# Other places modulo 256 bytes for the operands of two chains of fp32 matmuls

**Profile.** The page is one execution under the profiler, slowest core; times in us unless marked ns, Lnnn a source line. Parts: engine busy times, 40 slices in busy tenths (PEclk is TensorE's granted clock), DMA queues, the critical chain, the costliest instruction groups (busy, mean ns, idle before and its releaser), DMA issues.

```text
span 2040.2 us, 40259 instructions
## 1 busy us (share of the span) xinstructions
PE 2004.2 (98%) x16048; PEld 1670.1 (82%) x16048; DVE 1353.9 (66%) x2123; ACT 791.5 (39%) x1454; POOL 600.2 (29%) x873
## 2 busy tenths in 40 slices
PE   7899999999999999999999999999999999999999
PEld 5699999999887778787878888888877888888887
DVE  4677777773686777786686556655667565566556
ACT  4555555553434333333433333333334333333332
POOL 2376776770574776770030000000020000000000
PEclk9999999999999999999999999999999999999999
DMA  9443343331266677774434444343444344444432
GB/s 220 96 125 108 112 125 110 107 100 29 97 246 231 233 255 256 250 264 167 174 124 160 148 156 157 129 173 132 155 142 134 132 165 157 148 153 137 162 134 94
DMA packets 118521, 316.11 MB, mean 155 GB/s; under 512 B 11856, under 2 KB 45552, under 8 KB 118336
## 3 DMA queue, kind: packets, MB, share of 16 engines
q1 hardware_dynamic: 102432, 259.07, 39.4%
q0 software_dynamic: 14944, 53.68, 7.6%
q10 hardware_dynamic: 960, 0.79, 0.2%
HBM read 239.87 MB, written 71.27 MB: 153 GB/s over the span
## 4 chain that ended last, share of the span: by engine, by line
PE 92%; DVE 4%; issue 2%; ACT 1%; DMA 0%; SPq 0%; POOL 0%; DVEq 0%; ACTq 0%
PE ps L1604 23%; PE ps L1606 23%; PE ps L1605 23%; PE ps L1408 5%; PE ps L1409 4%; PE ps L1410 4%; PE ps L1481 3%; PE ps L1431 2%; PE ps L1520 1%; PE ps L1522 1%; DVE xs_lo L1106 1%; DVE tb L1294 1%; DVE tb L1331 1%; PE ps L1503 1%; PE ps L1443 0%
## 5 line engine op out<-in xcount | busy, mean ns | idle before, releaser
L1021 ACT ACTIVATE h_hi<-tb 128x512 fp32r<-128x512 f32 x378 | 239.0, 632 | 609.7 <-DVE tb L1331 570.5
L1606 PE MATMUL ps<-h_hi,w 128*128 128x512 f32 x1152 | 455.2, 395 | 0.0
L1604 PE MATMUL ps<-h_hi,w 128*128 128x512 f32 x1152 | 453.5, 394 | 0.4 <-DVE h_lo L1299 0.3
L1605 PE MATMUL ps<-h_lo,w 128*128 128x512 f32 x1152 | 451.8, 392 | 0.0
L821 ACT ACTIVATE tb<-ps 128x512 f32<-128x512 f32 x378 | 224.7, 594 | 348.6 <-PE ps L1606 343.2
L1299 DVE SCALAR_TENSOR_TENSOR h_lo<-tb,h_hi 128x512 fp32r<-128x512 f32 x382 | 272.0, 738 | 83.9 <-ACT h_hi L1021 81.0
L1294 DVE TENSOR_TENSOR tb<-ps,tb 128x512 f32<-128x512 f32 x252 | 172.8, 686 | 181.0 <-PE ps L1606 180.4
L1290 DVE TENSOR_TENSOR tb<-tb,ps 128x512 f32<-128x512 f32 x252 | 172.2, 685 | 179.2 <-PE ps L1606 178.8
L1331 DVE SCALAR_TENSOR_TENSOR tb<-tb,Pb 128x512 f32<-128x512 f32 x348 | 258.2, 742 | 25.0 <-DVE tb L1294 0.9
L1604 PEld LDWEIGHTS ps<-h_hi,w 128*128 128x128 f32 x1152 | 216.5, 188 | 51.8 <-issue 3.3
L1605 PEld LDWEIGHTS ps<-h_lo,w 128*128 128x128 f32 x1152 | 216.4, 188 | 49.9
(11 more groups left out here) (158 smaller groups left out, 3278.7 us busy)
## 6 DMA issues: line engine op xcount, KB each, us to landing
early<-w_rows SPq DMA_DIRECT2D x63, 1024.0 KB, 5.5
late<-w_rows SPq DMA_DIRECT2D x63, 896.0 KB, 5.2
w<-w_rows SPq DMA_DIRECT2D x128, 384.0 KB, 4.4
w_rows<-batch POOLq DMA_DIRECT2D x105, 384.0 KB, 3.4
w_rows<-w SPq DMA_DIRECT2D x64, 384.0 KB, 3.5
Pb<-p_rows SPq DMA_DIRECT2D x24, 512.0 KB, 6.1
w_raw<-w POOLq DMA_DIRECT2D x16, 576.0 KB, 6.2
w_raw<-w SPq DMA_DIRECT2D x16, 576.0 KB, 5.8
```

Of the source, the lines that this page charges most:

```text
L1021: nc.scalar.activation(h_hi[:, slot_of(G, b), :], tb[:, t_of(G, b), :], ACT.Relu).then_inc(h_hi_made, 1)
L1604: mm(o, w_hi, x_hi, start=start, stop=False, skip_group_check=True)
L1605: mm(o, w_hi, x_lo, start=False, stop=False, skip_group_check=True)
L1606: return mm(o, w_lo, x_hi, start=False, stop=stop, skip_group_check=True)
```

**Old kernel.**

- median of 3 runs: 2042.37 us (2037.97 to 2042.39)
- profiled execution: 2041.97 us, span 2040.2 us, granted clock 0.998
- TensorE matmul busy: 2004.2 us (98%), 16048 matmuls
- TensorE weight load busy: 1670.1 us (82%)
- VectorE / ScalarE / GpSimd busy: 1353.9 / 791.5 / 600.2 us
- chain that ended last: PE 92%, DVE 4%, issue 2%, ACT 1%

**Task.**

```python
def _moe_ref(x, w1, w2, w3, w_out):            # x: 3072 x 384, hidden 1024
    a = x @ w1
    b = x @ w2
    h = a * b @ w3
    return (h @ w_out).astype(np.float32)

def _moe2_ref(x, w_gate, w1, w2):              # 8 experts, D = 384, F = 1024
    ...                                        # P = exp(logits), then 8 rounds of
    ...                                        # row and column normalization
    out = np.zeros((N, D), dtype=np.float32)
    for e in range(E):
        h = np.maximum(x @ w1[e], 0.0)
        ye = h @ w2[e]
        out += P[:, e:e + 1] * ye
    return out.astype(np.float32)
```

**Patch.** The offsets are taken modulo 256 in place of 128. In the first mixture streamed tiles are put at 32 and weights at 0; in the second mixture weights are put at 0, and the streamed tiles get four unused elements (16 bytes) in front of a buffer at 32, which puts their data at 48. Each of the four buffers xs_hi, xs_lo, h_hi, h_lo gets its place by itself. No instruction, wait or transfer is added or removed.

```diff
-        LINE = 128
-        MOVING1, WEIGHTS1, MOVING, WEIGHTS = 64, 32, 32, 96
+        LINE = 256
+        MOVING1, WEIGHTS1, MOVING, WEIGHTS = 32, 0, 32, 0
+        SHIFT = 4
+        shifted = lambda t: t[:, SHIFT:].rearrange("p (i n) -> p i n", n=TW)
         behind = lambda at, by: (at - by + LINE - 1) // LINE * LINE + by
...
         spot[0] = behind(spot[0], MOVING)
-        xs_hi = sbs("xs_hi", [P, NP, TW], f32r)
-        xs_at = spot[0]
-        xs_lo = sbs("xs_lo", [P, NP, TW], f32r)
-        xs_sum = sb("xs_sum", [P, NP, TW], at=xs_at)
+        xs_hi = shifted(sbs("xs_hi", [P, SHIFT + NP * TW], f32r))
+        xs_at = spot[0] = behind(spot[0], MOVING)
+        xs_lo = shifted(sbs("xs_lo", [P, SHIFT + NP * TW], f32r))
+        xs_sum = shifted(sb("xs_sum", [P, SHIFT + NP * TW], at=xs_at))
...
         spot = [behind(wab_at, MOVING)]
-        h_hi = sbs("h_hi", [P, 6, TW], f32r)
-        h_lo = sbs("h_lo", [P, 6, TW], f32r)
+        h_hi = shifted(sbs("h_hi", [P, SHIFT + 6 * TW], f32r))
+        spot[0] = behind(spot[0], MOVING)
+        h_lo = shifted(sbs("h_lo", [P, SHIFT + 6 * TW], f32r))
```

**Predicted.** TensorE, busy 398.99 of 400 us, was taken to set the end. Savings of 4 us (first mixture) and 14 us (second) make 18 us, of which two thirds were counted on: 2030 us, range 2012 to 2050.

**Outcome.** The kernel now needs 0.54% more time.

The changed kernel takes 2052.94 us (median of 9 runs, 2044.92 to 2055.28) against 2041.44 us (9 runs, 2036.90 to 2044.99) for the kernel before in the same rounds: ratio 1.0054, 95% interval 1.0042 to 1.0067. It is slower by half a per cent. The profiled execution has a span of 2050.0 us against 2040.2.

The account below looks back on a forecast made before the run.

Parts of the forecast that it names:

- What bounds the kernel: From 1400 to 1800 us TensorE is busy 398.99 of 400 us; only 17 ns of each 230.3 ns pitch can move.
- First mixture, 4 us saved: Up and down projection: 864 matmuls each with x1 save 2.3 ns apiece, if the pitch difference belongs to the places.
- Second mixture, 14 us saved: Weights at 0 cover two 256-byte lines, not three; all pitches fall to 228.0 ns, 2.3 ns x 6,290 matmuls.
- The way to the other side, 2054 us: Second mixture: tiles 16 bytes off cost one more fetch per matmul, pitch 232.3 ns, about 2054 us; slower had chance 0.20.
- That the other engines' writes into shifted tiles have slack: VectorE's and ScalarE's writes into shifted tiles were said to have slack nearly everywhere; no size given.

**Why the prediction was wrong.**

Forecast was 2030 us (2012 to 2050) with 57% for faster; the kernel took 2052.94 us, 0.5% more than before.

The main cause: the pitch of back-to-back 512-column matmuls (the distance of two starts) depends on where the streamed tile and the weights lie relative to each other modulo 256 bytes, and the change took the second mixture from a mix of pitches of 226 to 236 ns, mean 230.66, to a layout (streamed tile at 48, weights at 0) that has two paces, 230.0 and 233.3 ns, and mostly falls into the slower. The mean became 232.59 ns, and over 6,240 matmuls that is 12.5 us. Chains of 48 such matmuls, with nothing else running, had the pace 233.3 ns in 27 of 32 starts and 230.0 in five, each held to the end of its chain.

**What bounds the kernel.** I said that TensorE, at full granted clock and busy 398.99 of 400 us, sets the end, and that only the 17 ns between the pitch of 230.3 ns and the 213.3 ns of the columns could move. That was right in the main. The medians follow the mean pitch of 512 columns: 2055.2 us at 233.29 ns with the streamed tiles at 32 and weights at 0, 2032.6 at 229.05 with them 64 apart, 2021.7 at 227.17 with both at the same place. The waits moved as well: the pitches that have one in them sum to 35.4, 45.0 and 49.5 us in these three, so that they take back a part of what a faster pitch gives. The Trainium skill, page "TensorE: Matmul & The Clock Gate", Part 2, "Back-to-back issue gap", gives N/2.4 + 2.5 ns for an isolated matmul's gap, an estimate of 216 ns here, and about 131 ns at 512 columns for a stream of weight loads and matmuls. The lowest of all layouts in these runs was 226.7, so the traces confirm neither for these fp32r matmuls with a weight load each.

**First mixture, 4 us saved.** I took the difference of 116.4 and 118.7 ns between two tiles for one of places, and let all tiles stand as the faster one. The direction held: with this half of the change alone the kernel took 2039.0 us, 0.1% less (ratio 0.9990, interval 0.9981 to 0.9999). The size was off: 1.9 us between the medians, and 1.0 us in the sum of the 256-column pitches. With the streamed tile 32 bytes behind its weights, chains alone ran at 116.7 or 117.8 ns, not always at the lower value that I had seen in one stretch; and at the places of x1 they ran at 117.3 or 118.6, not always at the higher one.

**Second mixture, 14 us saved.** This is the step that failed: the 512-column pitch was to fall by 2.3 ns, and it rose by 1.9, which is 12.5 us more in place of 14 us less. I assumed that weights at 0, which cover two 256-byte lines in place of three, would bring all pitches to the best I saw, 228.0 ns. Nothing in the trace showed that line counts matter, and they don't decide: with the weights at 0 and the streamed tiles at 32 the kernel ran at 233.3 ns and was the slowest of all (2055.2 us), while in chains of matmuls alone both at 32, where the weights cover three lines, had 226.7 ns, just as both at 0. I had even seen two paces, 232.3 and 228.0 ns, with the same tiles at the same places, and took from it only that part of the remainder was not the places. But two paces belong to those places: chains alone with the same two layouts in turn (streamed 160 with weights 224, and streamed 32 with weights 96) ran at 227.8 ns in four starts of eight and at 232.2 in the other four. So 228.0 ns was not what a good place gives everywhere, and it said nothing of the new places.

**The way to the other side, 2054 us.** The time came out, the reason didn't, so this was luck. I gave it to streamed tiles 16 bytes off, which would cost one more fetch per matmul. With the 16 bytes taken away and the weights left at 0, the kernel was not faster (2055.22 us against 2052.94); all its long stretches stood at 233.3 ns, where the changed kernel had 958 of 6,170 matmuls in stretches at 230.0. What the 16 bytes do cost is the best case: with streamed tiles and weights both at 48 the kernel took 2046.6 us, with both at 0 (and the first mixture as before) 2021.7 us.

**That the other engines' writes into shifted tiles have slack.** Nothing speaks against it: VectorE's busy time went from 1353.9 to 1354.7 us, ScalarE's from 791.5 to 792.4, so the writes cost no more, and TensorE's pitches with waits in them went from 42.9 to 41.8 us. How much slack there was, no run tested.

**What is shown and what stays open.** Shown is that on the 32-byte grid the distance, streamed place minus weights place modulo 256, sets the pace as long as one distance holds throughout: with all places moved by 32 bytes and the distances kept the time stayed within 0.2% (ratio 1.0007, interval 0.9997 to 1.0017), and equal places cut the time by 1.0% and distance 64 by 0.45%. Off that grid the distance isn't enough: with both at 48 chains ran at 230.0 to 233.3 ns, with both at 32 at 226.7. What in the chip does this is open. The Trainium skill, page "TensorE: Matmul & The Clock Gate", Part 2, "What happens when you issue a matmul", says that the stream and the weight load have two independent SBUF read ports and that loading "doesn't steal SBUF read bandwidth from the running matmul". By that sentence alone one would expect one pace for all; the runs do not show where the time goes, but the pace does follow the places of both, from 226.7 to 234.4 ns on the grid. When two layouts alternate, neither a stream's distance to its own weights nor that to the next ones decides alone. What picks one of two paces, and what changes it inside a stretch without a wait, wasn't found either. It repeats itself within a trace: seven stretches of 97 matmuls each, twice over, had the same order of paces in the changed kernel.

**What to carry to other kernels.**

Where matmuls with a fresh weight load follow each other without a wait, measure the distance of two starts, compare it with columns/2.4, and try the places of the streamed tiles and the weights: equal modulo 256, on multiples of 32 and all tiles alike, was best here for 512 columns of 4 bytes (226.7 ns), and the streamed tile 192 bytes behind its weights for 256 columns (113.3 ns in most starts). In these runs chains of 48 matmuls with the same sequence of operands came within 0.6 ns of the kernel's mean pitch, where every pair of layouts that takes turns was measured; with several starts they show whether a layout has one pace or several. A good pace seen in one stretch doesn't belong to a place until the same place has been seen in many.

**What the runs showed that I had not expected.**

- Two layouts can be slower together than either alone (a/b stands for a streamed tile at a and weights at b, modulo 256): 0/0 and 64/64 have 226.7 ns each, and 231.7 in turn. Alternating ones can be faster: 160/224 and 32/96 have 233.3 each, and 227.8 in half of their chains in turn.
- A pace can be held over more than a thousand matmuls: 1144 at 233.3 ns in the changed kernel, and some 1,110 at 230.0 in the kernel with only its second mixture changed, which then went to 233.3 without a wait. Whether the pace of these long stretches makes the changed kernel's wider spread (2044.92 to 2055.28 us in nine runs against 2036.90 to 2044.99) isn't shown; the kernel with streamed tiles at 32 and weights at 0, whose long stretches all ran at 233.3 in its trace, spread too (2051.09 to 2057.91 in five).
- Four bytes off is the worst seen (4/0: 237.5 to 238.3 ns), and 12 bytes off better than 32 (12/0: 228.9, 32/0: 233.3). The Trainium skill, page "SBUF — State Buffer", section "Operand start alignment", says that a start at any multiple of the element's size is legal and that its runs timed nothing. The runs here time it for TensorE: a legal place costs up to 5% of a matmul's pitch (238.3 ns against 226.7).
